# Levels 1 to 16 of a chunked linear attention as 64 products of 32 columns in place of 32 products of 64

**Trace summary.** How to read it: one execution, slowest core, us unless ns; L and a number is a source line. 1 busy time by engine, 2 the same in 40 slices (tenths; PEclk the granted TensorE clock), 3 DMA queues, 4 the chain that set the end, 5 groups by cost and what they waited for, 6 DMA issues and landing times.

```text
span 630.2 us, 22791 instructions
## 1 busy us (share of the span) xinstructions
PE 594.1 (94%) x10470; PEld 575.7 (91%) x10470; DVE 398.8 (63%) x672; ACT 218.3 (35%) x407; POOL 40.0 (6%) x67
## 2 busy tenths in 40 slices
PE   3668899999999999999999999999999999999997
PEld 3667789999999899999999989999999989999997
DVE  5987797884784775586684785586583362542616
ACT  4336545245243134134234134125133331322313
POOL 0000000300300200200300200200300200000000
PEclk9999799999999999999999999999999999999999
DMA  8551644031031030012021020102000000000000
GB/s 244 166 160 37 208 133 139 20 86 44 14 86 57 2 110 17 16 41 76 28 83 35 28 85 27 33 7 81 29 3 27 2 26 1 1 1 27 2 26 25
DMA packets 13329, 35.19 MB, mean 56 GB/s; under 512 B 1585, under 2 KB 7985, under 8 KB 11889
## 3 DMA queue, kind: packets, MB, share of 16 engines
q1 hardware_dynamic: 9776, 29.01, 15.7%
q10 hardware_dynamic: 3456, 4.72, 2.1%
HBM read 29.01 MB, written 4.72 MB: 54 GB/s over the span
## 4 chain that ended last, share of the span: by engine, by line
PE 86%; DVE 5%; issue 4%; ACT 3%; DMA 2%; SPq 0%; DVEq 0%; ACTq 0%
PE ps L818 86%; DMA w<-in_w_dram 1%; DVE gate L783 1%; DMA rk_next<-in_rk_dram 1%; DVE rk L609 1%; ACT fk L480 1%; ACT x2s L456 0%; DVE rk_next L609 0%; ACT fk L456 0%; DVE us L741 0%; ACT gate L456 0%; DVE wp L609 0%; DVE gate L609 0%; DVE at_next L668 0%; ACT us L456 0%
## 5 line engine op out<-in xcount | busy, mean ns | idle before, releaser
L818 PE MATMUL ps<-us,ch 128*128 128x256 f32 x1296 | 165.8, 283 | 2.0 <-DVE us L741 1.6
L818 PE MATMUL ps<-hid,ch 128*128 128x256 f32 x1296 | 165.5, 282 | 0.5 <-issue 0.5
L818 PEld LDWEIGHTS ps<-us,ch 128*128 128x128 f32 x1296 | 157.3, 188 | 4.1 <-DVE us L741 2.2
L818 PEld LDWEIGHTS ps<-hid,ch 128*128 128x128 f32 x1296 | 157.3, 188 | 1.6 <-issue 0.6
L720 DVE SCALAR_TENSOR_TENSOR hid<-ps,hid 128x512 fp32r<-128x512 f32 x72 | 49.8, 691 | 152.7 <-ACT hid L552 152.4
L552 ACT ACTIVATE hid<-ps 128x512 fp32r<-128x512 f32 x72 | 42.8, 595 | 157.7 <-PE ps L818 157.6
L783 DVE SCALAR_TENSOR_TENSOR gate<-xf,cw,gate 128x256 f32<-128x256 f32 x144 | 62.3, 479 | 2.4 <-ACT gate L532 1.5
L818 PE MATMUL ps<-rk 48*64 48x32 f32 (+1 forms) x2240 | 47.4, 243 | 16.9 <-DVE rk L609 12.3
L818 PEld LDWEIGHTS ps<-rk 48*64 48x64 f32 (+1 forms) x2240 | 44.0, 162 | 20.3 <-issue 18.5
L609 DVE TENSOR_TENSOR rk<-rk,wp 112x1024 f32<-112x1024 f32 x35 | 43.3, 1236 | 9.9 <-PE ps L818 9.8
L818 PE MATMUL ps<-outw,x2s 128*128 128x384 f32 x216 | 40.7, 339 | 2.2 <-ACT x2s L456 1.8
(11 more groups left out here) (86 smaller groups left out, 615.5 us busy)
## 6 DMA issues: line engine op xcount, KB each, us to landing
rk<-in_rk_dram SPq DMA_DIRECT2D x7, 896.0 KB, 6.6
w<-in_w_dram SPq DMA_DIRECT2D x12, 448.0 KB, 3.7
vs<-in_v_dram SPq DMA_DIRECT2D x12, 384.0 KB, 6.5
out_dram<-gate ACTq DMA_DIRECT2D x24, 192.0 KB, 1.9
rk_next<-in_rk_dram SPq DMA_DIRECT2D x5, 896.0 KB, 6.3
gate<-in_moe_w_ch_dram SPq DMA_DIRECT2D x6, 384.0 KB, 3.5
xf<-in_moe_w_ch_dram SPq DMA_DIRECT2D x6, 384.0 KB, 3.2
gate<-in_moe_w_tok_dram SPq DMA_DIRECT2D x2, 384.0 KB, 7.8
```

The lines of the kernel that those rows point to most:

```text
L818: return nc.tensor.matmul(out, lhsT, rhs, start=start, stop=stop, skip_group_check=True, **kw)
```

**Starting point.**

| | before |
|---|---|
| median of 3 runs | 631.77 us (629.71 to 634.18) |
| the profiled execution, span | 630.2 us |
| TensorE matmuls, busy | 594.1 us (94%), 10470 instructions |
| TensorE weight loads, busy | 575.7 us (91%), 10470 instructions |
| VectorE busy | 398.8 us (63%) |
| ScalarE busy | 218.3 us (35%) |
| share of the chain that ended last | TensorE 86%, VectorE 5%, issue 4%, ScalarE 3%, DMA 2% |
| first memset of PSUM on VectorE (128x768) | 0.97 to 1.67 us |
| zeroing of A's four tiles behind it | ends at 6.00 us |
| first decays landed, first product of decays on VectorE | 8.70 us |

**Task.**

```python
for t in range(S):                      # S = 768, B = 4, H = 8, D = 48
    kt, vt, rt, wt = k[:, :, t], v[:, :, t], r[:, :, t], w[:, :, t]
    cur = einsum('bhd,bhe->bhde', u[None] * kt, vt)
    y[:, :, t] = einsum('bhd,bhde->bhe', rt, state + cur)
    state = wt[:, :, :, None] * state + einsum('bhd,bhe->bhde', kt, vt)
x = y as (B, S, 384)
x = x + relu(x.T @ w_tok1) @ w_tok2     # over tokens, transposed back
x = x + relu(x @ w_ch1) @ w_ch2         # over channels
out = (sigmoid(causal_conv5(x)) * (x @ w_val)) @ w_out
```

**Patch.** Levels 1, 2, 4, 8 and 16 call `near_scores` in place of `scores`. It makes the 32 positions of k in each half of a chunk stationary and multiplies them by r of the same half only: the output stands at a quarter of the partitions (0, 32, 64 or 96) and half of the level's columns. A level thus has 64 products of half the stationary and half the moving columns; level 32, whose blocks are in different halves, keeps `scores`. The last products of eight tiles count `lev_done` up, so the waits on it are for 8 a super unit, 4 at level 32. The parts of a bank that are no longer written were never picked by the masks; the six banks are zeroed whole at the start.

```diff
+NEAR = CH // 2
...
+        def levelled(m, supers):
+
+            return (4 if m == CH // 2 else 8) * supers
...
-                need(act, lev_done[1], 4 * tenant(s))
+                need(act, lev_done[1], levelled(1, tenant(s)))
...
-                    act.wait_ge(lev_done[m], 4 * (s + 1))
+                    act.wait_ge(lev_done[m], levelled(m, s + 1))
...
-                    dve.wait_ge(lev_done[m], 4 * (s + 1))
+                    dve.wait_ge(lev_done[m], levelled(m, s + 1))
...
-            nc.vector.memset(ps[:, PAIR_BANK[2]:, CH // 2 * PH // 2:PH // 2 * D], 0.0).then_inc(zero_done, 1)
+            nc.vector.memset(ps[:, PAIR_BANK[2]:, :], 0.0).then_inc(zero_done, 1)
...
+            def near_scores(s, bank, cols, stationary, moving, done):
+
+                for at0, (p2, q) in enumerate((p2, q) for p2 in range(2) for q in range(QS)):
+                    for two in range(2):
+                        ph = (2 * two + p2) * QS + q
+                        for part in range(2):
+                            for par in range(2):
+                                rows, turn = slice(par * CH, par * CH + D), slot(par, 2 * two)
+                                first, to = ph * CH + part * NEAR, turn * CH + part * NEAR
+                                at1 = at0 * cols + part * cols // 2
+                                ins = mm(ps[to:to + NEAR, bank + two, at1:at1 + cols // 2],
+                                         stationary[rows, first:first + NEAR], moving(rows, first), True)
+                                if at0 == PH // 2 - 1:
+                                    ins.then_inc(done, 1)
...
-                    scores(s, bank, CH, first_k[home(s)],
-                           lambda rows, ph: first_r[home(s)][rows, ph * CH:(ph + 1) * CH], lev_done[1])
+                    near_scores(s, bank, CH, first_k[home(s)],
+                                lambda rows, first: first_r[home(s)][rows, first:first + NEAR], lev_done[1])
+                elif name == "L32":
+                    pe.wait_ge(next_done[CH // 4], s + 1)
+                    scores(s, bank, CH // 2, k_sides[landing(s)],
+                           lambda rows, ph: r_sides[landing(s)][rows, ph * CH + CH // 2:(ph + 1) * CH],
+                           lev_done[CH // 2], CH // 2)
                 elif name[0] == "L":
                     m = int(name[1:])
                     pe.wait_ge(next_done[m // 2], s + 1)
-                    scores(s, bank, CH // 2, k_sides[landing(s)],
-                           lambda rows, ph: r_sides[landing(s)][rows, ph * CH:(ph + 1) * CH]
-                           .rearrange("p (n two i) -> p n two i", two=2, i=m)[:, :, 1], lev_done[m],
-                           CH // 2 if m == CH // 2 else CH)
+                    near_scores(s, bank, CH // 2, k_sides[landing(s)],
+                                lambda rows, first: r_sides[landing(s)][rows, first:first + NEAR]
+                                .rearrange("p (n two i) -> p n two i", two=2, i=m)[:, :, 1], lev_done[m])
```

**Predicted.** It took TensorE to bound the kernel where the levels run: 631.8 us plus 13.5 for woven levels and 3 for the prologue gave 648 us, 80% range 613 to 658, with 0.57 for slower by over 1%.

**After the run.** Change in run time: +16.6%.

| | before | after |
|---|---|---|
| median | 632.97 us (629.71 to 635.06, 4 runs) | 737.61 us (734.21 to 744.45, 4 runs) |
| ratio | | 1.166, 95% interval 1.161 to 1.172 |
| span of the profiled execution | 630.2 us | 732.4 us |
| TensorE matmuls, busy | 594.1 us, 10470 | 626.6 us, 14310 |
| TensorE idle, nothing shown that it waits for ("issue") | 14.0 us in 11 gaps | 85.8 us in 42 gaps |

The kernel became 105 us slower, where 16 were forecast. First the page of after: the engines, and the DMA queue that carries instructions (packets, MB, share).

What follows compares the result with a forecast made beforehand.

Steps and rivals of the forecast that it cites:

- TensorE bounds the woven stretch, so a level's cost moves the end one for one.: Where levels run among dense products: TensorE busy 137.94 of 140 us from 80 to 220 us, VectorE has slack.
- A small product costs about what a product of level 32 costs, 22 ns, so 45 woven levels add 13.5 us.: Dense stretch: 64 small products make a level 1.33 to 1.44 us against 1.03, about 0.3 us more.
- The prologue loses 0.2 us a level, 3 us.: Prologue: a full level goes from about 1.9 to 2.1 us, over 15 levels, some of it falling into waits.
- Nothing else is lost in the woven stretch.: Woven stretch: the sum holds only 13.5 us for 45 levels' products and no further term there.
- The longer memset is free.: Start: memset grows from 0.70 to an estimated 2.8 us, zeroing ends before first decays land at 8.7 us; costs nothing.
- The strongest way to the other side: All 60 levels: eight tiles make a product 11 ns, giving back 18 to 20 us; faster by over 1% had chance 0.28.

**Why the prediction was wrong.**

The main cause: the change doubles the instructions of 60 levels, from 128 to 256 each, and the supply of TensorE's instructions can't follow. They are loaded in blocks of 256. Where the engine runs blocks off faster, they came 3.61 to 3.94 us apart in the quiet part of the prologue, and up to 7.02 us where data was being loaded; a level of 64 small products takes 1.6 us in the prologue and 1.2 in the woven stretch, and the engine then waits up to 2 us and more. Its unexplained idle time rose from 14.0 to 85.8 us, 72 of the 105 us lost, and 34 of the 35 stops of 1 us or more end 2.2 to 2.8 us after a packet on the instruction queue started. With half of the small products left out, as many instructions as before, the kernel took 621.9 us; with each old product issued twice, as many instructions as after, it took 741.8 us, about the changed kernel's 737.6, though TensorE was busy 56 us longer in it.

- **TensorE bounds the woven stretch, so a level's cost moves the end one for one.** Right: 71.7 of the lost 105 us are there, and the 128.7 us behind the last level are unchanged.
- **A small product costs about what a product of level 32 costs, 22 ns, so 45 woven levels add 13.5 us.** About right. The sum took 0.3 us a level; twice level 32's 0.72 us less the 1.03 of a full level would be 0.41, or 18.5 us, so the product's price was high by more than the term shows. A level streams in 1.2 us where it took 1.0, and the busy time of the levels there rose by 10.0 us, from 50.1 to 60.1. Of the array's eight tiles, little came at full clock: a level's products last 1.26 us, and 1.34 us with the same products on four tiles.
- **The prologue loses 0.2 us a level, 3 us.** This is the step that failed worst. The stream got shorter, 1.6 us for 1.9, and yet the levels came 3.61 to 3.94 us apart in the stretch looked at, and the prologue is 30.0 us longer, 2 us a level. With the small products in the prologue alone the kernel took 661.6 us, 27.4 more. The sum had a price for a product and none for the loading of its instructions: that term was put at nothing.
- **Nothing else is lost in the woven stretch.** Wrong, for the same reason. The woven stretch lost 71.7 us. A block of 256 instructions that falls on one or two levels can end in a wait: 39.4 us of them behind 110 us. With the same instructions ordered so that dense matmuls stand between a level's parts, 14.2 us stayed. The time fell only to 729.9 us, since that order has a price of its own: the kernel before with its levels cut in the same way took 689.3 us, and there a change between small and full products cost 0.13 us.
- **The clock.** It was in no term. In a gap of 2.6 us the granted clock went from 1.00 to 0.50, and 18 dense matmuls took 4.0 us for 2.2. The busy time of the two channel layers in the woven stretch went from 249.3 to 261.5 us with the same matmuls, and the other dense groups' from 109.8 to 117.2, 20 us in all. The mean granted clock of the stretch was 0.95.
- **The longer memset is free.** Right: alone, it gave 633.5 us beside 634.2. The memset took 2.62 us, and VectorE had zeroed everything at 8.4 us.
- **The strongest way to the other side, 613 us through tiles that run at the same time.** It did not come: at full clock eight tiles streamed 6% faster than four, and the waits took up even that.

The woven loss of 71.7 us is then 37.5 us of idle time, 10 of the levels' own products, 20 of dense work that ran slower, and 4.6 that are not split further. The prologue's 30 us are wait on balance: its busy time fell by 1.7 us. Within that, the groups from its last transposes to the token layer were busy 10.0 us, against 7.3 before. What stays open is that the parts of the change, run one at a time, cost 27.4 and 63.1 us, 14 less than both together.

The range missed too, because it was built around the two prices of a product, both read from levels of 128 instructions with room behind them. The profile before had the hint: gaps of up to 3.0 us in the prologue, marked "issue", in which no engine was waited for, a queue of 82 packets of 16 KB, and 3.8 us for two levels of the prologue, hardly more than the time of a block. Had each level been priced as one block, 15 levels at 3.66 us for 1.9 give 26 us for the prologue, near the 27.4 that it cost alone.

**What to carry to other kernels.**

Count the instructions that a change adds to each engine, and divide: 256 TensorE instructions (64 float32 products) that ran in clearly less than 3.7 us mostly ended here in a wait, however small the products. A split into smaller products pays only if a block's worth of them lasts longer than that, and a gap marked "issue" at regular distance, with one packet on the instruction queue in each period, is how it looks; compare the times at which the packets start with those at which the gaps end. Where the number can't fall, put long instructions between the short ones, but in few, large parts: each change between small and full products cost time too.

**What was not expected of the hardware.**

- The supply's period hardly depended on what ran: 3.66 us apart with 1.60 us bursts on eight tiles and with 1.94 us bursts on four. Of the 3.66 us, 1.2 pass from the start of a burst to the start of the next packet and 2.4 from there to the next burst.
- The period is longer where data moves. The bursts at 47.33 and 52.13 us are 4.80 us apart, with the data queue's packets at 85% of the DMA engines' time between them; the instruction packet started 2.4 us after the burst in place of 1.2. In the first 30 us, where the data queues are busiest (DMA share 0.92 in the first 20), waits of 5.4 and 6.6 us stand. That data transfers delay the packet fits these rows, but no run tested it.
- On eight tiles a level of small products lasts 1.60 us in the prologue and 1.26 in the woven stretch; on four tiles 1.94 and 1.34. Eight tiles gave 18% in the prologue and 6% where the engine was faster. The prologue's slower levels stand beside a granted clock of 1.00 in the rows, so the rows don't tell which of the two levels it ran at. The same eight transposes took 1.76 us at 56.09 us and 1.01 at 63.26 in the kernel before; after the change they still took 1.75 at 90.42.
- A change between level 32's products (48x32) and full 128x128 ones cost 0.13 us, and cutting up to 54 levels into four parts between dense matmuls cost the kernel before 56 us.
